# Expert value products in a three-stage transformer kernel: 64-query halves, two units at a time, a third probsT buffer

**Trace summary.** The page is one execution under the profiler, slowest core; times in us unless marked ns, Lnnn a source line. Parts: engine busy times, 40 slices in busy tenths (PEclk is TensorE's granted clock), DMA queues, the critical chain, the costliest instruction groups (busy, mean ns, idle before and its releaser), DMA issues.

```text
span 465.4 us, 7400 instructions
## 1 busy us (share of the span) xinstructions
PE 447.2 (96%) x2956; PEld 385.1 (83%) x2956; DVE 188.8 (41%) x417; ACT 169.9 (37%) x373; POOL 62.2 (13%) x63
## 2 busy tenths in 40 slices
PE   0999999999999999999999999999999999999996
PEld 0788988889888988898988888888888888888885
DVE  6687465864567375463244343211111111111110
ACT  1586046655776147664232222213111113111112
POOL 4386300000000502000243330000000000000000
PEclk9999999999999999999999999999999999999999
DMA  8985029400355136000032521002000002000002
GB/s 235 251 227 133 2 68 272 137 1 7 91 136 161 74 81 192 1 1 1 14 123 68 162 58 32 0 1 90 1 0 0 1 1 92 0 0 1 0 1 90
DMA packets 25346, 32.65 MB, mean 70 GB/s; under 512 B 14720, under 2 KB 14736, under 8 KB 25312
## 3 DMA queue, kind: packets, MB, share of 16 engines
q1 hardware_dynamic: 24656, 29.57, 22.5%
q0 software_dynamic: 656, 2.60, 1.9%
HBM read 25.87 MB, written 3.15 MB: 62 GB/s over the span
## 4 chain that ended last, share of the span: by engine, by line
PE 90%; ACT 3%; DMA 2%; DVE 2%; SPq 1%; issue 1%; ACTq 0%; DVEq 0%
PE ps L914 21%; PE ps L915 21%; PE ps L913 21%; PE ps L980 7%; PE ps L868 4%; PE ps L968 4%; PE ps L895 3%; PE ps L953 2%; PE ps L881 2%; DMA vT<-in_v_cols 2%; PE ps L907 2%; PE ps L954 2%; PE ps L988 1%; SPq L300 1%; PE ps L871 1%
## 5 line engine op out<-in xcount | busy, mean ns | idle before, releaser
L770 DVE SCALAR_TENSOR_TENSOR h_lo<-ps,h_hi 128x512 fp32r<-128x512 f32 x48 | 33.2, 691 | 140.5 <-ACT h_hi L532 139.8
L532 ACT ACTIVATE h_hi<-ps 128x512 fp32r<-128x512 f32 x48 | 28.8, 600 | 143.1 <-PE ps L915 142.8
L915 PE MATMUL ps<-h_hi,w2b_lo 128*128 128x512 f32 x156 | 61.4, 393 | 0.0
L914 PE MATMUL ps<-h_lo,w2b_hi 128*128 128x512 f32 x156 | 61.3, 393 | 0.0
L913 PE MATMUL ps<-h_hi,w2b_hi 128*128 128x512 f32 x156 | 60.7, 389 | 0.0
L980 PE MATMUL ps<-v_exp,probsT 128*128 128x65 f32 x336 | 43.2, 270 | 0.0
L980 PEld LDWEIGHTS ps<-v_exp,probsT 128*128 128x128 f32 x336 | 41.1, 192 | 0.4
L722 DVE TENSOR_REDUCE neg_max<-ps 128x1 f32<-128x768 f32 (+5 forms) x48 | 29.5, 621 | 23.5 <-PE ps L956 23.2
L868 PE MATMUL ps<-k_win,q_bd 128*128 128x120 f32 x192 | 28.1, 293 | 10.8 <-DVE k_win L621 10.8
L914 PE MATMUL ps<-y_lo,wf_hi 128*128 128x512 f32 x96 | 38.1, 397 | 0.0
L913 PE MATMUL ps<-y_hi,wf_hi 128*128 128x512 f32 x96 | 38.0, 396 | 0.0
(11 more groups left out here) (134 smaller groups left out, 856.0 us busy)
## 6 DMA issues: line engine op xcount, KB each, us to landing
v_win<-in_v_rows SPq DMA_DIRECT2D x24, 195.0 KB, 2.8
stage<-in_w_up SPq DMA_DIRECT2D x8, 512.0 KB, 3.9
w_stage<-in_w_down SPq DMA_DIRECT2D x16, 256.0 KB, 3.9
kT<-in_k_cols SPq DMA_DIRECT2D x8, 400.0 KB, 5.7
q_bd<-in_q_tiles SPq DMA_DIRECT2D x48, 64.0 KB, 4.3
vT<-in_v_cols SPq DMA_DIRECT2D x8, 384.0 KB, 5.9
q_b<-q_a SPq DMA_DIRECT2D x16, 192.0 KB, 3.2
out_t<-out_sb SPq DMA_DIRECT2D x12, 256.0 KB, 2.0
```

Source lines behind the costliest of these rows:

```text
L532: nc.scalar.activation(h_hi[:, n % 2, :], bank(4 + n % 2), ACT.Relu).then_inc(h_hi_made, 1)
L770: nc.vector.scalar_tensor_tensor(h_lo[:, n % 2, :], bank(4 + n % 2), 0.0, h_hi[:, n % 2, :], ALU.max, ALU.subtract).then_inc(h_ready, 1)
L914: mm(out, w_hi, x_lo, start=False, stop=False, skip_group_check=True)
L915: return mm(out, w_lo, x_hi, start=False, stop=stop, skip_group_check=True)
```

**Starting point.**

| | before |
|---|---|
| median of 3 runs | 466.97 us (466.91 to 467.57) |
| profiled execution, its time | 467.21 us |
| its span in the trace | 465.4 us |
| TensorE matmul (PE) busy | 447.2 us, 96% |
| TensorE weight load (PEld) busy | 385.1 us, 83% |
| DVE / ACT / POOL busy | 188.8 / 169.9 / 62.2 us |
| share of PE in the chain that ended last | 90% |
| value products of the units, L980, 336 records | 43.2 us busy, 270 ns mean, 7% of the chain |
| value products of the local attention, L895, 384 records | 16.5 us busy, 228 ns mean, 3% of the chain |

**Task.**

```python
# stage 1: local attention (window 16) plus 24 block summaries  -> x (2, 768, 512)
# stage 2: four experts, the best two of each token are kept
for e in range(4):
    q, k, v = x @ wq[e], x @ wk[e], x @ wv[e]            # 64 columns each
    scores = scale * (q @ k.transpose(0, 2, 1))
    scores = np.where(causal, -1e9, scores)
    a = np.exp(scores - scores.max(-1, keepdims=True))
    a /= a.sum(-1, keepdims=True) + 1e-09
    ye = a @ v @ wo[e]
    for kk in range(2):
        out += (topk[:, :, kk] == e)[..., None] * w[:, :, kk:kk+1] * ye
# stage 3: u = x + (x^T @ U @ V)^T ; result u + relu(u @ w_ch1) @ w_ch2
```

**Patch.** Each value product of a unit, with 128 queries as the columns of the weights, becomes two products with 64 of the queries each, which write the two halves of the PSUM partitions; the halves alternate within the key blocks. The value products of units s - 4 and s - 3 are both issued in even steps s, and none in odd steps. `probsT` has three buffers instead of two, and the region that holds it is 3 KiB per partition larger.

```diff
+P_RING = 3
...
-        expert = Region("expert", 60.125)
+        expert = Region("expert", 63.125)
...
-        probsT = expert.place("probsT", [P, 2, S], F32)
+        probsT = expert.place("probsT", [P, P_RING, S], F32)
...
-                        if a == 0 and u >= 2:
-                            act.wait_ge(pv_done, b * UNITS + (u - 1))
-                        nc.scalar.activation(probsT[:, u % 2, P * a:P * z], bank(4 + k % 2, 0, P * (z - a)), copy
+                        if a == 0 and u >= P_RING:
+                            act.wait_ge(pv_done, b * UNITS + (u - P_RING + 1))
+                        nc.scalar.activation(probsT[:, u % P_RING, P * a:P * z], bank(4 + k % 2, 0, P * (z - a)), copy
...
-                    last = mm(bank(quad_bank(u // 4), o, o + DV), probsT[:, u % 2, P * j:P * j + P],
-                              v_exp[:, j, e, :], start=(j == 0), stop=(j == n - 1))
+                    for half in range(2):
+                        rows = slice(QT * half, QT * half + QT)
+                        last = mm(bank(quad_bank(u // 4), o, o + DV)[rows, :],
+                                  probsT[:, u % P_RING, P * j + QT * half:P * j + QT * half + QT],
+                                  v_exp[:, j, e, :], start=(j == 0), stop=(j == n - 1))
...
-                    if 0 <= step - 3 < UNITS:
+                    if step % 2 == 0 and step >= 4:
+                        unit_values(b, step - 4)
                         unit_values(b, step - 3)
```

**Forecast.** TensorE was taken to set the pace in both expert stretches: 10 us from halves, less 4.8 us for width changes, left about 5.3; less 0.7 us waiting at DVE, net about 4.6 us, giving 462.4 us, range 459.8 to 465.2.

**Effect.** New time over old: 0.9912, so faster.

The changed kernel takes 462.93 us (462.89 to 463.25, four runs) against 466.94 us of the kernel before in the same session: a ratio of 0.9912, 95% interval 0.9900 to 0.9924, or 4.0 us less.

The account below looks back on a forecast made before the run.

Parts of the forecast that it names:

- A half's record: Value products in expert stretches: 39 ns a record as in local attention, 1.09 us a pair instead of 1.51, 10 us less.
- The change of width: Score products right behind the halves: return to full width costs about 0.2 us, 24 times, 4.8 us in all.
- The waits: Around steps 8 to 12 of the first batch, faster TensorE waits for DVE's next-batch maxima: 0.7 us off the gain.
- The pairing itself: Value products of two units issued together: only 24 changes back to full width, 4.8 us.
- The third buffer: probsT: covers the later start of the first unit's values, as its copy waits for a unit long multiplied; no cost taken.
- The other side: Accumulating halves do not overlap, 54 ns each: nothing gained, 24 width changes add 4.8 us, 471.8 us; slower given 0.08.

**Why the prediction was right, and where its sum was not.**

It forecast 462.4 us with a range of 459.8 to 465.2; 462.93 us were measured. The main cause is the one it named: two 64-query halves that alternate run beside each other on TensorE, so that a pair of units takes 0.97 us of its stream instead of 1.51. But what it expected of TensorE's stream and what it expected of the waits were each off by 3.7 us, in opposite directions. That the sum came within 0.6 us of the measured time is luck.

**A half's record is cheap because the halves alternate: right, and cheaper than forecast.** The prediction took 39 ns a record from the local attention, 1.09 us for a pair of units instead of 1.51 us, 10 us in all. A pair takes 0.97 us in the changed kernel; 24 x (1.51 - 0.97) = 13 us is an estimate of the whole. The 39 ns held a fixed share: with the halves multiplied for each unit by itself, 4 records took 0.27 us and 24 took 0.85 us, which is 0.15 us for the way in and 29 ns a record. That the alternating order does it, and not the narrower weights alone, was shown: with all key blocks of one half ahead of the other the same records took 1.25 to 1.50 us and the kernel 469.13 us, 1.0025 of the kernel before. The Trainium skill, "TensorEngine Tiling (Array Packing)", section "Tiling Modes", says that different tiles of the array can load weights and multiply in parallel; these two orders agree with it.

**The change of width: right in kind, smaller than forecast.** The prediction took 0.2 us for each of 24 changes back to full width, 4.8 us. The scores behind a pair took 0.37 us instead of 0.23, which is 0.14 us and 3.4 us in all. Together the two terms give 13 - 3.4 = 9.6 us; TensorE's busy time in the two expert stretches, the time from the first scores to the last value product of each batch, fell by 9.04 us, where the sum had 5.3. Busy time is itself no exact measure of the stream: with the new order but full-width products it was 80.44 us, against 81.18 us before for the same products. The same section of the Trainium skill says that a change of the tiling mode drains TensorE; the 0.15 us in and 0.14 us out agree with such a stop, whose cause no run here isolates.

**The waits: the step that failed, in size and in cause.** The prediction took off 0.7 us, a figure worked out from no row, for a faster TensorE that waits at DVE's key maxima in the first batch. TensorE's idle time in the two stretches rose from 1.44 to 5.89 us, by 4.45 us. So of 9.04 us taken from its stream 4.59 came out in the stretches and 4.0 in the time. The faster products by themselves hardly open these waits: with the halves in the old order, unit by unit, TensorE was idle for 1.73 us, and with the new order but full-width products already for 4.44 us. Two sources were shown, and they are not separate parts of the 4.45 us:

- DVE's side work for the second batch. With the maxima and sums cut to 2 of 24 blocks the first stretch of the changed kernel was 2.55 us shorter. That edit, with the key conversions of two experts thinned as well, brought the changed kernel to 460.53 us and left the kernel before, where TensorE was idle for only 1.44 us, at 466.93, no measurable change (ratio 0.9999). The gap grew from 4.0 to 6.4 us.
- The order by pairs, which the prediction held to be covered. It looked only at the buffer. With the new order and buffers but full-width products the kernel took 469.40 us, 2.1 us more than the kernel before in the same session. At the start of a batch the value products that had filled TensorE's wait for the first row maximum (0.97 us) and exponential (0.91 us) come a step later. At the key maxima and the value sums this kernel was idle for 0.93 and 0.60 us, against 1.19 and 0.68 us in the changed kernel: the order opens those waits too, and the chain runs through the side work there. The key conversions at the start of a batch stand in the changed kernel's chain, but thinning them left the idle time of the second stretch at 2.13 us, against 2.28: a wait of nearly the same length stands behind them.

What of the rest stands behind the splitting of the down-projection weights, which ACT and DVE do between the units of the second batch and which the chain shows there (0.63 and 0.69 us, with TensorE idle for 0.54 us around them), was not tried apart and stays open.

**The pairing itself earned little, if anything.** The prediction counted on it to halve the changes of width. With halves for each unit by itself TensorE was busy 5.3 us longer, but the kernel took 463.76 us, 0.9929 of the kernel before against 0.9912 for the full change; the intervals (0.9907 to 0.9951 and 0.9900 to 0.9924) overlap, and the profiled stretches differ by 1.0 us, in one execution each. What the pairing saves on the stream it mostly gives back as waits.

**The third buffer: right.** The prediction said that it covers the later value products. With two buffers the changed kernel took 474.89 us, 1.0162 of the kernel before: ACT's copy waits for those products, its exponential waits behind the copy, and TensorE waits for the exponential.

**The other side: not what happened.** Accumulating halves overlap as those of the local attention do; the 471.8 us forecast for the case that they do not lies near the 469.13 us of the order in which they overlap less.

**What to carry to other kernels.**

When a float32 product has few moving columns, look whether its price falls with them; here a record (two to a product) with 65 columns cost 106 to 108 ns and one with 120 cost 110 ns. If it does not fall, write the two halves of its output as alternating 64-column products, and price them from two stretches of different length, so that the fixed way in does not hide in the price of one. A term for TensorE's stream is not yet a term for the time: here the halves in the old order took 3.90 us from the stream and 3.61 us from the stretches, while the halves in pairs took 9.04 us from the stream and only 4.59 us from the stretches. Before work is gathered later in the order, ask what waits it used to fill, at the start of each batch and beside the other engines' side work, and whether the buffer behind it still comes free in time.

**What the runs showed that was not expected.**

- The order of two loops over the same products moved a pair of units from 0.97 to as much as 1.50 us.
- The price of alternating halves is a straight line: 0.27, 0.50, 0.73 and 0.85 us for 4, 12, 20 and 24 records.
- The shorter products opened hardly any waits by themselves (TensorE idle for 1.73 us instead of 1.44); their order by pairs did, also at full width (4.44 us).
- One buffer less turned a kernel that is 4.0 us faster than before into one that is 1.6% slower.
